# Column sums of the later chunks in two lots, and the first two up products moved ahead of the second flag

### What does this kernel compute?

```python
# layer 1: q, k, v, f_logit are [2, 8, 768, 48]
f = 1 / (1 + exp(-f_logit))
for t in range(768):
    state = f[t] * state + outer(k[t], v[t]);  y[t] = q[t] @ state
# layer 2: x [1536, 384], w_in [384, 2048], w_out [2048, 384]
h = x @ w_in
g = h * tanh(where(h > 20, h, log1p(exp(min(h, 20)))))
x = g @ w_out
# layer 3: w_gate [384, 8], w1 [8, 384, 1024], w2 [8, 1024, 384], capacity 384
e, p = argmax(x @ w_gate), softmax(x @ w_gate)[argmax]
out = p * (relu(x @ w1[e]) @ w2[e])        # for the tokens that fit
```

### What was edited?

The second `total` becomes two. The one for chunks 3 to 8 stands in TensorE's order behind `y` of chunk 1, ahead of `scores` of chunk 2; it needs four of the five gate pieces. The one for chunks 9 to 11 stands behind `y` of chunk 2. The first `up` product follows it, ahead of the second flag's transpose; the second `up` stands between `pre` and `state` of chunk 3. The other engines' orders stay as they are.

```diff
--- before.py
+++ after.py
@@ -52,7 +52,7 @@
 SPLITS = 8
 E20 = float(np.exp(np.float32(20.0)))
 GATES = [(0, 1), (1, 3), (3, 6), (6, 9), (9, 12)]
-FIRST = 2
+FIRST, LATE = 2, GATES[-1][0]
 INITS, ZEROS = 4, 2
 CHOICE, PLACE = 2, 5
 
@@ -119,7 +119,11 @@
             out.append(("w_in", T - 1))
         if T < 2:
             out.append(("weights", T + 1))
-    return out + [("total", 1), ("flag", 1), ("pre", TG), ("mix", TG), ("state", TG, 0)]
+        else:
+            out += [("total", 2), ("ahead", 0)]
+        if T == 1:
+            out.append(("total", 1))
+    return out + [("flag", 1), ("pre", TG), ("mix", TG), ("ahead", 1), ("state", TG, 0)]
 
 
 def body_schedule():
@@ -1108,23 +1112,28 @@
 
             def total(i, unsafe):
 
-                pe.wait_ge(s_nl, (FIRST, len(GATES))[i])
+                pe.wait_ge(s_nl, (FIRST, len(GATES) - 1, len(GATES))[i])
                 ones = c_("ones", 0, PIECE)
                 if i == 0:
                     for q in range(QUARTERS):
                         last = mm(b0[q * PIECE:(q + 1) * PIECE, 0:DM], ones, nl[:, min(q, TG - 1), 0:DM], start=True,
                                   stop=True)
+                    last.then_inc(s_lc, 1)
+                elif i == 1:
+                    sums_read(2, unsafe)
+                    for T in range(TG, LATE):
+                        r, q = divmod(T - TG, QUARTERS)
+                        mm(acc[q * PIECE:(q + 1) * PIECE, r, 0:DM], ones, nl[:, T, 0:DM], start=True, stop=True)
                 else:
-                    sums_read(2, unsafe)
+                    for T in range(LATE, NT - 1):
+                        r, q = divmod(T - TG, QUARTERS)
+                        mm(acc[q * PIECE:(q + 1) * PIECE, r, 0:DM], ones, nl[:, T, 0:DM], start=True, stop=True)
                     for r in range(2):
-                        for q in range(QUARTERS):
-                            mm(acc[q * PIECE:(q + 1) * PIECE, r, 0:DM], ones, nl[:, TG + QUARTERS * r + q, 0:DM],
-                               start=True, stop=True)
                         for q in range(QUARTERS):
                             part = min(q, KC - 1) * P
                             last = mm(acc[q * PIECE:(q + 1) * PIECE, r, DM:DM + P], ones, nl[:, NT - 1, part:part + P],
                                       start=True, stop=True)
-                last.then_inc(s_lc, 1)
+                    last.then_inc(s_lc, 1)
 
             def sums_read(chunks, unsafe):
 
@@ -1372,7 +1381,7 @@
                         state(*item[1:])
                     elif item[0] == "y":
                         y(item[1])
-                    elif item[0] == "up" and item[1] < NG * NF1:
+                    elif item[0] == "ahead" or item[0] == "up" and 2 <= item[1] < NG * NF1:
                         up(item[1], unsafe)
                     elif item[0] == "down":
                         down(item[1])
```

### What does the profiler show before the change?

One profiled execution on the slowest core, in us unless ns is written; L12 is line 12 of the kernel. 1 busy time (PEld: TensorE's weight loads), 2 busy tenths in 40 slices (PEclk: granted clock), 3 DMA queues, 4 the chain that ended last, 5 costly groups with the idle time before them and its releaser, 6 DMA issues.

```text
span 484.5 us, 8937 instructions
## 1 busy us (share of the span) xinstructions
PE 432.3 (89%) x3440; PEld 403.7 (83%) x3440; DVE 335.9 (69%) x656; ACT 244.6 (50%) x484; POOL 136.3 (28%) x112
## 2 busy tenths in 40 slices
PE   2577799999999999999999999706999999999993
PEld 1355488999889999889999999606999999999993
DVE  1586779887886766876667887643867867877831
ACT  3182567766564546555465676511553553563420
POOL 0520212314314423125333474140023023113112
PEclk9797999999999999999999999955999999999998
DMA  8999663730023030200160010019367667568100
GB/s 289 411 351 391 225 191 117 271 93 2 18 76 110 35 93 1 86 9 35 37 241 0 3 49 1 1 61 350 120 215 251 217 207 257 204 197 287 50 31 31
DMA packets 31477, 68.00 MB, mean 140 GB/s; under 512 B 2612, under 2 KB 22092, under 8 KB 31040
## 3 DMA queue, kind: packets, MB, share of 16 engines
q1 hardware_dynamic: 24640, 53.09, 32.4%
q10 hardware_dynamic: 4480, 9.49, 5.1%
q0 software_dynamic: 2304, 4.74, 2.6%
HBM read 55.47 MB, written 14.19 MB: 144 GB/s over the span
## 4 chain that ended last, share of the span: by engine, by line
PE 80%; DMA 7%; DVE 5%; issue 4%; ACT 1%; POOL 1%; POOLq 0%; SPq 0%; ACTq 0%; DVEq 0%
PE acc L1270 21%; PE bank L1253 20%; PE bank L1315 7%; PE acc L1315 7%; DMA xs<-dispatched 6%; PE bank L1302 5%; PE bankA L1302 5%; PE bankA L1230 3%; PE bankA L1168 2%; PE bankA L1150 2%; PE bankA L1253 2%; PE bankA L1152 1%; PE acc L1282 1%; DMA nl<-in_f_logit 1%; PE bank L1204 1%
## 5 line engine op out<-in xcount | busy, mean ns | idle before, releaser
L479 POOL TENSOR_SCALAR mu<-mu 128x384 f32<-128x384 f32 x64 | 79.9, 1248 | 179.9 <-ACT mu L601 179.9
L869 DVE TENSOR_TENSOR g_raw<-mh,ml 128x384 f32<-128x384 f32 x64 | 36.0, 562 | 48.7 <-ACT ml L609 48.3
L1270 PE MATMUL acc<-w_out_hi,g_hi 128*128 128x392 f32 x192 | 65.7, 342 | 0.7 <-DVE g_lo L882 0.5
L959 DVE TENSOR_TENSOR w_lo<-stage,w_hi 128x768 fp32r<-128x768 f32 x64 | 59.7, 954 | 8.6 <-ACT w_hi L618 8.6
L1270 PE MATMUL acc<-w_out_hi,g_lo 128*128 128x392 f32 x192 | 65.2, 340 | 0.0
L1270 PE MATMUL acc<-w_out_lo,g_hi 128*128 128x392 f32 x192 | 65.2, 340 | 0.0
L1253 PE MATMUL bank<-xT_hi,w_in_hi 128*128 128x384 f32 x177 | 64.5, 365 | 0.6 <-issue 0.5
L498 POOL DMA_INDIRECT out<-xa,tok x24 | 28.6, 1190 | 128.4 <-DVE xa L990 112.5
L1253 PE MATMUL bank<-xT_lo,w_in_hi 128*128 128x384 f32 x177 | 59.5, 336 | 0.0
L1253 PE MATMUL bank<-xT_hi,w_in_lo 128*128 128x384 f32 x177 | 59.4, 336 | 0.0
L611 ACT ACTIVATE g_hi<-g_raw 128x384 fp32r<-128x384 f32 x64 | 33.6, 525 | 44.1 <-DVE g_raw L869 44.1
(11 more groups left out here) (164 smaller groups left out, 1045.1 us busy)
## 6 DMA issues: line engine op xcount, KB each, us to landing
stage<-in_moe_w SPq DMA_DIRECT2D x16, 1536.0 KB, 7.6
qkk<-in_qk SPq DMA_DIRECT2D x12, 704.0 KB, 5.3
dispatched<-far SPq DMA_DIRECT2D x4, 1158.0 KB, 10.8
xs<-dispatched SPq DMA_DIRECT2D x8, 579.0 KB, 7.6
vt<-in_v SPq DMA_DIRECT2D x12, 384.0 KB, 4.6
w_in_raw<-in_moe_w_in ACTq DMA_DIRECT2D x4, 768.0 KB, 9.3
w_turned<-in_moe_w_out_turned ACTq DMA_DIRECT2D x1, 3072.0 KB, 17.7
w_out_raw<-in_moe_w_out ACTq DMA_DIRECT2D x2, 1536.0 KB, 16.5
```

The costliest lines, as they stand in the source:

```text
L479: nc.gpsimd.tensor_scalar(mu[:, n % 2], mu[:, n % 2], E20, None, ALU.min).then_inc(s_um, 1)
L869: vec.tensor_tensor(g_raw[:, (n - 1) % GR], mh[:, (n - 1) % 2], ml[:, (n - 1) % 2], ALU.mult).then_inc(s_g, 1)
L959: vec.tensor_tensor(lo[:, part], stage[m][:, part], hi[:, part].bitcast(FP32), ALU.subtract).then_inc(s_lo, 1)
L1270: last = mm(acc_bank[j][:, 0:WO], gT[a][:, n % GR, j * P:(j + 1) * P], w[b][:, f], start=(f == 0 and a == b), stop=(f == NF1 - 1 and a == 1))
```

### How long did it take before?

| what | value |
|---|---|
| median time of 3 runs | 486.23 us |
| profiled execution, its own time | 486.32 us |
| its span in the profile | 484.5 us |
| mean granted TensorE clock | 0.961 |
| busy share of TensorE / VectorE / ScalarE / GpSimd | 89% / 69% / 50% / 28% |
| `scores` of chunk 2 on TensorE (L1168) | 33.39 to 34.55 us |
| the second `total` on TensorE (L1121, L1125) | 41.93 to 44.98 us |
| the maximum for the second flag (DVE L750) | 45.03 to 46.26 us |
| first and second up product (L1253) | 51.01 to 52.83 and 54.23 to 56.26 us |
| TensorE busy in 60 to 72 us, in 72 to 84 us | 11.23 us, 12.00 us |

### Faster or slower?

The kernel needs nearly the same time, 0.48% less.

The changed kernel takes 483.68 us (median of 17 runs, 480.94 to 485.53) against 485.79 us for the kernel before in 17 runs (483.74 to 487.62). The ratio is 0.9952 with a 95% interval of 0.9937 to 0.9967, so it is faster by 2.3 us (1.6 to 3.1 us; the two medians are 2.1 us apart). The profiled execution of the changed kernel took 483.68 us, its span is 481.9 us, its mean granted clock 0.964 (0.961 before).

What follows compares the result with a forecast made beforehand. VectorE's order and waits for single results were taken to bound the changed stretch. Terms of 0.2 + 1.7 gave 1.9 us, 3.3 us with the clock; 2.6 us was taken, so 483.6 us, range 481.9 to 486.0.

Steps and rivals of the forecast that it cites:

- The first lot of sums costs 0 to 0.2 us.: Ahead of chunk 2's scores: six sums at about 1.1 us, then scores ending near 37.3 us; cost 0 to 0.2 us.
- If the clock stays up through `y`, that gives 1.4 us.: At `y` of chunk 2: a busier TensorE ahead may keep the clock up, 1.8 us instead of 3.2, giving 1.4 us.
- The maximum for the second flag starts 0.5 us nearer to VectorE's low part.: At the second flag: the maximum, begun at 45.03 us, would wait only for VectorE's low part, over at about 44.5 us.
- VectorE's wait of 1.74 us goes.: At VectorE's first bounded product: made early, it ends the 1.74 us wait and moves the chain to the gate-weight copy up.
- The idle ahead of the gate-weight transposes may bring the clock down, and give back 3 us or more.: Gate-weight product ends about 3 us before its copy; clock at 0.50 for some 7 us would mean about 486.8 us.
- The sum, 2.6 us between 1.9 and 3.3.: Total gain: 0.2 + 1.7 = 1.9 us without the clock, 3.3 us with it; 2.6 us taken.
- two cases: The total gain without the clock staying up, 1.9 us, and with it, 3.3 us.
- the clock term: At `y` of chunk 2: 1.4 us gained if the clock stays up.
- the other side's term: Ahead of the gate-weight copy: a clock fall for some 7 us gives back 3 us or more, time about 486.8 us.
- The second up product, ahead of the state product, takes 0.3 us of what the flag gains.: Before the state product at 49.67 us: the second up product leaves 0.2 us of the flag's 0.5 us.

### Why was the prediction right?

The forecast was 483.6 us, and 483.68 us were measured. The direction and both gains came as forecast; that the number fits to 0.1 us is luck (see the sum below). The 2.3 us are two gains of about equal size and a loss. All places below are counted from one VectorE product ahead of the change (`k` of chunk 2), since executions reach it up to 1.2 us apart, and each is read from one traced execution.

The first gain is TensorE's granted clock: 1.68 us at the transpose of the second flag. In the kernel before the clock stood at 0.50 (1.2 GHz) from 37.4 to 44.2 us; TensorE had worked 0.88 us in the 2.8 us ahead of the fall. `y` of chunk 2 took 3.21 us and the sums for the second flag 3.05 us. In the changed kernel the clock stands at 1.00 (2.4 GHz) there, and `y` takes 1.79 us. The proof is the kernel before with three spare matmuls in the idles ahead of `y` and no other change: the clock stayed up, the transpose came 2.12 us earlier, and the kernel took 1.4 us less. The Trainium skill, "TensorE: Matmul & The Clock Gate", section "What's actually happening", describes this gate: half rate when the array has been idle, full rate when it has been busy. The trace agrees in its two levels: its clock stands at 0.50 or 1.00, and a value between appears only where a window holds a change. Not every idle lowered the clock, though: in one execution TensorE idled 4.85 us and the clock stayed at 1.00.

The second gain is VectorE's wait of 1.74 us for its first bounded product: it is gone, and the gate-weight transposes come 3.44 us earlier, 1.76 us more than the flag's. The loss is a new fall of the clock behind a longer idle ahead of those transposes: 0.95 us.

**The first lot of sums costs 0 to 0.2 us.** Too low. It delays the scores of chunk 2, and `y` of chunk 2 starts 8.28 us after VectorE's product instead of 7.83: 0.45 us. The sums took 1.48 us where 1.1 us had been put down.

**If the clock stays up through `y`, that gives 1.4 us.** The size was right (3.21 to 1.79 us). What was missing is that parting the sums does not get it alone. With the sums parted and the up products left behind the flag, the kernel took 486.49 us, no less than before: TensorE then idled 2.38 us for the flag's maximum, the clock fell behind that, and the 1.67 us won at the flag were lost again by the time of the gate-weight transposes. With two spare matmuls in that wait the same kernel took 1.4 us less than before. In the changed kernel the first up product fills it. The prediction counted that product only as earlier data for VectorE.

**The maximum for the second flag starts 0.5 us nearer to VectorE's low part.** The size was right: it starts 0.88 us behind the start of that part where it was 1.51 us. But it is the clock that brings it and not the parting. In the kernel before with three spare matmuls the sums stood in one lot and the distance was 0.88 us too. So parting the sums, taken by itself, costs 0.45 us; its use is to keep TensorE busy ahead of `y`.

**VectorE's wait of 1.74 us goes.** Right: the transposes come 3.44 us earlier, where the sum with the clock had 3.3 us. Against the kernel with parted sums and two spare matmuls, whose clock was up too, the two early up products brought 1.66 us there.

**The idle ahead of the gate-weight transposes may bring the clock down, and give back 3 us or more.** The mechanism came, the size did not. The idle was 2.77 us (forecast about 3), and the clock stood at 0.50 from about 58.3 to 61.7 us, half as long as the 7 us assumed. `y` of chunk 3 is 2.49 us earlier where the transposes were 3.44: 0.95 us given back. The scores of chunk 3 grew by 0.18 us and the third up product by 1.35 us (1.77 to 3.12 us), less the 0.59 us that TensorE waited behind that product before and no longer does. With three spare matmuls in that idle there was no fall, and `y` of chunk 3 came 0.73 us earlier than in the changed kernel.

**The sum, 2.6 us between 1.9 and 3.3.** It was a mean of two cases, neither of which is what happened: the clock term came in full, and the other side's term took back about 1 us. Together, 3.44 less 0.95, that is 2.49 us in the trace and 2.3 us in the time. So the number was right partly because a gain taken at half and a loss left out of the sum offset each other. The cost of the first lot was left out of the sum too.

**The second up product, ahead of the state product, takes 0.3 us of what the flag gains.** It brings nothing, and it causes the fall above. With only the first one ahead the transposes came as early (25.57 us behind VectorE's product against 25.60), the idle ahead of them was 1.18 us, the clock stayed at 1.00, and the kernel took 482.29 us, 3.4 us less than before. That interval (2.2 to 4.7 us) overlaps the changed kernel's; the 0.98 us at `y` of chunk 3 is seen in the trace.

Two things stay open. From the first load of expert slots to the end the profiled executions took 158.2 to 160.0 us in no order that follows the change, so gains below 1 us are seen at the landmarks and not resolved in the times. And how long the clock is down differs between executions with the same work: the kernel with only the up products moved has the same work up to `y` of chunk 2 as the kernel before, yet its clock was at 0.50 for 3.4 us there and not for 6.8. How often each length comes was not measured. It may be why the times gain less than the traces (1.4 against 2.2 us with the three spare matmuls), which is not shown.

### What carries over to other kernels?

Where TensorE waits for a result of another engine, ask what clock it has behind the wait: work moved into one gap leaves another. In this stretch gaps of 2.38, 2.73 and 2.77 us were each followed by half clock for some microseconds, while single gaps of 1.2 and 1.7 us were not; gaps of 1.58 and 1.96 us with only 0.88 us of work between them were, too. These are places where it happened and not a limit: elsewhere one gap of 4.85 us passed without a fall. Move independent work into the wait that is longest, and no more than fills it; the second product moved here paid for nothing and emptied a later gap. A few matmuls whose result is thrown away are a cheap experiment that tells the cost of the clock from the cost of the order.

### What did the hardware show that was not expected?

- A kernel with three more matmuls, and nothing else changed, was faster by 1.4 us (ratio 0.9972, 0.9957 to 0.9987).
- The fall can come late. Behind an idle from 54.1 to 56.8 us the clock was still at 1.00 until about 58.3 us, so the matmuls right behind the gap ran at full rate, and the third up product, 2 us on, took 3.12 us instead of 1.77. In the kernel with only the sums parted the idle ended at 44.1 us and the clock was at 1.00 until past 45 us. Whoever looks for the cause at the slow instruction finds no wait there. It need not be late: in the kernel before the clock fell at 37.4 us, 0.4 us into the idle of 1.96 us.
- The same work does not always bring the same fall. In the kernel before TensorE idled from 14.9 to 19.9 us and the clock fell at 16.9 us; in the kernel with the sums parted and two spare matmuls it idled from 15.0 to 19.9 us, and the clock stayed at 1.00 from 12 to 24 us. So the trace of one execution shows what the clock did in it, and the effect of a change on the clock needs the times of many.
- An idle that is not on the path that sets the end still costs: the 2.38 us wait for the maximum with only the sums parted left the gate-weight transposes no earlier (0.36 us later), although the flag was ready 1.67 us sooner.
